# Reciprocals ahead of the next minimum, one mask later, fewer spare products and narrower turns in a fused attention and MoE kernel

## What was changed

On GpSimd the mask of tile 2 moves behind three scalings. On VectorE the reciprocals of head `s - 1` (`total`) move ahead of the minimum of tile 4 of head `s`. TensorE makes one spare product in each place in place of two. The last block of q and k and the block of tile 0 are turned from 64 rows into 64 columns, in place of 128, and so the memset of the unused rows of `raw` falls away.

```diff
--- before.py
+++ after.py
@@ -822,7 +822,7 @@
                 nc.gpsimd.tensor_scalar(part_slot(c)[:, 0], stage[:, c % 4], 1.0, 1.0, ALU.mult, ALU.mult
                                         ).then_inc(s_ohi, 1)
 
-            pool.wait_ge(s_zero, 5)
+            pool.wait_ge(s_zero, 4)
             for s in STEPS:
                 hide(s - 1, 1)
                 hide(s - 1, 0)
@@ -839,10 +839,10 @@
                 if s in X_STEP:
                     add_x(*X_STEP[s])
                 hide(s, 3)
-                hide(s, 2)
                 scale(s - 1, 0)
                 scale(s - 1, 1)
                 scale(s - 1, 2)
+                hide(s, 2)
                 scale(s - 1, 3)
                 scale(s - 1, 4)
 
@@ -1138,7 +1138,6 @@
                 return nc.vector.tensor_tensor(dst, src, hi_part.bitcast(F32), ALU.subtract)
 
             nc.vector.memset(ones, 1.0).then_inc(s_ones, 1)
-            nc.vector.memset(raw[REST:P, :, 4, :, :], 0.0).then_inc(s_zero, 1)
             nc.vector.memset(rawv[REST:P, :, 0, :], 0.0).then_inc(s_zero, 1)
             nc.vector.memset(k2[D:2 * D, :, 1, :].bitcast(F32), 0.0).then_inc(s_zero, 1)
             nc.vector.memset(probs[:, :, 0:P], 0.0).then_inc(s_zero, 1)
@@ -1259,8 +1258,8 @@
                 cut_lo(hid[:, r, 1, 0:w], xp[:, n % 4 // 2, r, 0:w], hid[:, r, 0, 0:w]).then_inc(s_g2lo, 1)
 
             for s in STEPS:
+                total(s - 1)
                 maxima(s, 4)
-                total(s - 1)
                 for c in CUT_STEP.get(s - 1, []):
                     part_lo(c)
                 if s in X_STEP:
@@ -1366,7 +1365,7 @@
         @block.tensor
         def _(pe):
             pe.wait_ge(s_const, 5)
-            pe.wait_ge(s_zero, 5)
+            pe.wait_ge(s_zero, 4)
 
             def qk_turn(h):
 
@@ -1375,8 +1374,9 @@
                 pe.wait_ge(s_raw[h % 3], 64 * (h // 3) + 64)
                 need(pe, s_o, h - 2)
                 for c in range(QT):
-                    both = raw[:, h % 3, c, :, :].rearrange("p a d -> p (a d)")
-                    last = nc.tensor.transpose(flat[:, Q_AT + c * P:Q_AT + (c + 1) * P], both, ident[:, :])
+                    n = P if c < QT - 1 else REST
+                    both = raw[0:n, h % 3, c, :, :].rearrange("p a d -> p (a d)")
+                    last = nc.tensor.transpose(flat[:, Q_AT + c * P:Q_AT + c * P + n], both, ident[0:n, 0:n])
                 last.then_inc(s_qt, 1)
 
             def scores(h, t):
@@ -1409,7 +1409,8 @@
                 need(pe, s_ptlo, {1: TURNS * h, 2: 0, 3: TURNS * h + 1, 4: TURNS * h + 3}[t])
                 if t == 1:
                     pe.wait_ge(s_prob, QT * h + 1)
-                    nc.tensor.transpose(flat[:, t_at(1):t_at(1) + P], probs[:, h % 2, 0:P], ident[:, :])
+                    nc.tensor.transpose(flat[:, t_at(1):t_at(1) + REST], probs[0:REST, h % 2, 0:P],
+                                        ident[0:REST, 0:REST])
                 pe.wait_ge(s_prob, QT * h + t + 1)
                 for kt in range(t + 1):
                     c0 = PCOL[t] + (0 if kt == 0 else START[kt])
@@ -1458,7 +1459,7 @@
                 if g is None:
                     if 0 <= s < VAL_STEP:
                         pe.wait_ge(s_first, 2)
-                        spare_products(2)
+                        spare_products(1)
                     return
                 n, tile, j, kk = early_unit(g)
                 if kk == 0:
```

## The program it belongs to

```python
cum = np.cumsum(np.log(np.clip(f, 0.0001, 1.0)), axis=-1)
decay = cum[:, :, :, None] - cum[:, :, None, :]
scores = np.matmul(q, k.transpose(0, 1, 3, 2)) / np.sqrt(D)
scores = np.where(causal, -1000000000.0, scores + decay)
scores = scores - np.max(scores, axis=-1, keepdims=True)
attn = np.exp(scores)
attn = attn / (np.sum(attn, axis=-1, keepdims=True) + 1e-09)
x = np.matmul(attn, v)                    # then heads side by side: [2304, 512]
x = (1.0 / (1.0 + np.exp(-(x @ w_gate))) * (x @ w_val)) @ w_out
h = x @ w2_in
out = np.where(h > 0.0, h, np.exp(np.minimum(h, 0.0)) - 1.0) @ w2_out
```

## Where the time went without the edit

| | before |
|---|---|
| median of three runs | 1080.52 us |
| profiled execution, own time | 1082.57 us |
| profiled execution, span | 1080.8 us |
| mean granted TensorE clock | 0.995 |
| TensorE matmul busy | 1055.4 us (98%) |
| VectorE busy | 579.5 us (54%) |
| ScalarE busy | 530.1 us (49%) |
| GpSimd busy | 399.2 us (37%) |

### Its profile

One profiled execution on the slowest core, in us unless ns is written; L12 is line 12 of the kernel. 1 busy time (PEld: TensorE's weight loads), 2 busy tenths in 40 slices (PEclk: granted clock), 3 DMA queues, 4 the chain that ended last, 5 costly groups with the idle time before them and its releaser, 6 DMA issues.

```text
span 1080.8 us, 16584 instructions
## 1 busy us (share of the span) xinstructions
PE 1055.4 (98%) x5718; PEld 928.9 (86%) x5718; DVE 579.5 (54%) x1192; ACT 530.1 (49%) x1174; POOL 399.2 (37%) x615
## 2 busy tenths in 40 slices
PE   7999999999999999999999999998998999999998
PEld 6988888888887878888899888998998988888887
DVE  6788777777653643323232244777778764332323
ACT  5777787787772222222222133667666662222222
POOL 4789888777751511000010134544354331000000
PEclk9999999999999999999999999999999999999999
DMA  5777789778743634223130301342333464434423
GB/s 124 180 211 214 159 227 225 198 213 210 201 124 123 211 88 146 69 79 96 49 98 2 117 20 40 98 170 94 132 132 108 148 222 147 137 105 128 136 79 117
DMA packets 148195, 145.36 MB, mean 134 GB/s; under 512 B 66640, under 2 KB 102992, under 8 KB 148112
## 3 DMA queue, kind: packets, MB, share of 16 engines
q1 hardware_dynamic: 147056, 144.04, 46.3%
q10 hardware_dynamic: 1056, 0.26, 0.1%
HBM read 97.00 MB, written 47.26 MB: 133 GB/s over the span
## 4 chain that ended last, share of the span: by engine, by line
PE 82%; DVE 6%; POOL 4%; ACT 3%; issue 2%; DMA 2%; SPq 1%; ACTq 0%; DVEq 0%; POOLq 0%
PE ps L1581 18%; PE ps L1441 16%; PE ps L1443 16%; PE ps L1442 16%; PE ps L1436 4%; PE ps L1417 4%; PE ps L1401 2%; PE ps L1402 2%; DVE wgo L1138 2%; PE ps L1379 2%; PE ps L1454 1%; POOL probs L734 1%; DMA stage<-in_moe_w_out_dram 1%; DVE late_acts L1243 1%; DVE wv L1138 1%
## 5 line engine op out<-in xcount | busy, mean ns | idle before, releaser
L1581 PE MATMUL ps<-wgo,hid 128*128 128x512 f32 x594 | 140.8, 393 | 1.9 <-DVE hid L1138 1.9
L1581 PEld LDWEIGHTS ps<-wgo,hid 128*128 128x128 f32 x594 | 112.5, 190 | 26.0 <-issue 2.2
L1138 DVE TENSOR_TENSOR hid<-xp,hid 128x512 fp32r<-128x512 f32 (+2 forms) x81 | 51.7, 638 | 126.1 <-ACT hid L1036 126.0
L1441 PE MATMUL ps<-acts,wgo 128*128 128x512 f32 (+2 forms) x306 | 110.6, 361 | 4.2 <-DVE late_vbuf L1138 4.2
L1036 ACT CAST hid<-xp 128x512 fp32r<-128x512 f32 (+1 forms) x80 | 46.1, 578 | 137.2 <-PE ps L1581 136.6
L1442 PE MATMUL ps<-acts,wgo 128*128 128x512 f32 (+2 forms) x306 | 110.4, 361 | 0.0
L1443 PE MATMUL ps<-acts,wgo 128*128 128x512 f32 (+2 forms) x306 | 110.3, 361 | 0.0
L1178 DVE CUSTOM_DVE_ANT_0 probs<-ps,decay 128x576 f32<-128x576 f32 (+4 forms) x160 | 74.7, 486 | 59.2 <-PE ps L1402 57.0
L1076 ACT ACTIVATE sig<-ps 128x512 f32<-128x512 f32 (+1 forms) x60 | 33.3, 555 | 142.5 <-PE ps L1443 142.5
L1441 PE MATMUL ps<-acts,wv 128*128 128x512 f32 (+2 forms) x262 | 102.3, 391 | 0.0
L773 POOL TENSOR_TENSOR xp<-xp 128x512 f32<-128x512 f32 (+1 forms) x28 | 35.7, 1276 | 167.2 <-DMA xp<-x_scratch 166.3
(11 more groups left out here) (199 smaller groups left out, 2440.1 us busy)
## 6 DMA issues: line engine op xcount, KB each, us to landing
hidden_scratch<-late_acts SPq DMA_DIRECT2D x96, 192.0 KB, 1.9
decay<-cum_scratch SPq DMA_DIRECT2D x62, 288.0 KB, 4.7
xp<-hidden_scratch SPq DMA_DIRECT2D x64, 256.0 KB, 2.7
xp<-x_scratch SPq DMA_DIRECT2D x48, 256.0 KB, 4.2
x_scratch<-xo SPq DMA_DIRECT2D x64, 144.0 KB, 3.0
val_scratch<-gval SPq DMA_DIRECT2D x36, 256.0 KB, 2.8
vbuf<-val_scratch SPq DMA_DIRECT2D x36, 256.0 KB, 2.7
stage<-in_moe_w_out_dram SPq DMA_DIRECT2D x28, 256.0 KB, 3.8
```

The lines of the kernel that those rows point to most:

```text
L1138: return nc.vector.tensor_tensor(dst, src, hi_part.bitcast(F32), ALU.subtract)
L1441: nc.tensor.matmul(o, w(0), x(0), start=start, stop=False)
L1581: last = nc.tensor.matmul(o, hid[:, n % 2, a, m * P:(m + 1) * P], out2_w(u)[:, lo, :], start=u == 0 and a + lo == 0, stop=u == U2 - 1 and ...
```

## Measured

Slower: a run takes 2.1% more time than it did.

The changed kernel takes 1103.12 us (median of four runs, 1102.68 to 1105.69); the kernel before takes 1081.09 us beside it (four runs, the three above among them). The ratio is 1.0207 with a 95% interval of 1.0186 to 1.0228. The change makes the kernel slower by about 22 us.

A forecast was written before the change was run, and what follows sets the result against it. It took TensorE, then GpSimd, to bound heads 0 to 10 and TensorE alone later: about 6 us there, some 0.4 us from the memset and 1.5 to 2 us from turns, together 8 us, so 1072.5 us, range 1066 to 1079.

The forecast's parts named there:

- The scalings would start 0.4 to 0.9 us earlier, which helps: Attention, heads 0 to 10: with the reciprocal ahead of tile 4's minimum, GpSimd's scalings can start 0.4 to 0.9 us earlier.
- VectorE's delay would be covered by TensorE's products: Attention, VectorE: the minimum of tile 4 comes 0.35 us later, which TensorE's products cover.
- the only limit from head 11 on: Attention from head 11 on: TensorE is without gaps, so only the turns count, 1.5 to 2 us over 21 heads.
- Two turns of 64 columns would each save 0.03 to 0.05 us: Two transposes a head, 128 to 64 columns: each loses 0.03 to 0.05 us, 1.5 to 2 us over 21 heads.
- The memset taken out would give some 0.4 us: Kernel start: the memset taken out ahead of TensorE's first work gives some 0.4 us.
- Halved spare products would give up to 0.89 us a step: Attention, heads 0 to 10: halving takes off 1.33 us, less 0.44 us not won, so at most 0.89 us a step.
- The later mask would free GpSimd: Attention, heads 0 to 10: GpSimd, idle 1.47 us before masking tile 2, is no longer stopped by that mask.
- The rival of the prediction, a falling clock: First eleven heads: halved spare products lower TensorE's clock, some 2 us more each step, 1100 us; slower given 0.07.

## Review

### Why the prediction was wrong

The prediction was 1072.5 us, 8 us faster; the kernel became 22 us slower. The main cause is VectorE's new order, the reciprocals ahead of the minimum of tile 4, which lets GpSimd's scalings start ahead of a subtraction on VectorE and hold it up: 2.99 us in place of 0.87, in 16 steps. The second cause is the narrow turns (64 rows in place of 128, with the memset that they make needless). With both put back the kernel takes 1080.74 us; with the narrow turns alone added, 1090.36 (9.6 more); with the order alone added, 1098.01 (17.3 more); with both, 1103.12 (22.4 more). Together they cost less than their sum, since in 13 of the steps the slower of the two sets the length: 10.45 us by TensorE with the turns, 10.79 us by VectorE with the order, and 10.79 us with both.

**The scalings would start 0.4 to 0.9 us earlier, which helps.** They did start earlier: 0.72 us after ScalarE began its last read of the row sums (54.47 to 55.19), in place of 1.53 us (73.05 to 74.58). That was the harm. In 16 steps VectorE takes the low part of a weight with a subtraction of two operands in SBUF. Before, it followed the start of the reciprocal by 0.10 us and ran ahead of GpSimd's scalings. With the reciprocals ahead of the minimum, 0.76 us of other work lies between the two, GpSimd starts first, and the subtraction lasts 2.99 us in place of 0.87, until GpSimd's whole series (three scalings, the mask, two scalings) is over. Four low parts of x that have no weight ahead of them take 3.0 us too. When only this subtraction was moved back to the place right behind the reciprocals, it took 0.65 us, and the next one with two SBUF inputs, the low part of x, took 2.88 us. That settles it as a wait for GpSimd and not a slow operand. The Trainium skill states this in "SBUF — State Buffer", section "Who interferes with whom": a VectorE instruction with two SBUF inputs contends with a GpSimd instruction that reads SBUF, and the order of issue decides which of them is blocked. The runs agree with both halves, the second by 1.56 us for three scalings that took 1.22 us when they ran first; they add that the loser stayed out for at least four GpSimd instructions in a row. It does not always: before the change the subtraction began while the mask was under way and still came ahead of the scalings, though these followed the mask without a gap. What decides this no run shows.

**VectorE's delay would be covered by TensorE's products.** The prediction counted a minimum of tile 4 that comes 0.35 us later and stopped there. The chain runs on: the low part of the weight (2.99 us in place of 0.87), then the minima of tiles 3 and 2, then the low part of the turned rows, for which the turns of tile 3 wait. The step that failed is that it costed the moved instruction and not the ones behind it. With the order alone added, each of steps 5 to 11 (a low part of a weight in each, spare products in TensorE) took 11.04 us, against 9.62 us before the change. The prediction held TensorE to be the only limit from head 11 on; there the 13 steps with a low part of a weight or of x took 10.79 us, against 10.03.

**Two turns of 64 columns would each save 0.03 to 0.05 us.** The sign was wrong. A chain row of 0.11 us for a matmul of 128 columns was read as time for columns. It is the distance at which weights are loaded, and spare products of 64 columns with 128 rows kept it. That the loads set this distance is argued from here: no run made a load shorter. What a narrow turn does change is its rows: the load of 64-row weights stands behind a gap of 0.17 to 0.19 us, and the full load behind it comes late in turn. With spare products of 64 rows, loads followed each other at 0.11 us within one number of rows, 64 or 128, and at 0.31 us where it changed, in either direction. The two turns of a head cost 0.52 us together, and a projection step went from 9.93 to 10.45 us when TensorE was its limit. The Trainium skill, in "TensorE: Matmul & The Clock Gate", section "The mechanism", says in one line that weight loads overlap matmuls under way only when the row group differs, and in another that a load into the background weight buffer may go ahead too. The traces differ from the first line: with 128 rows on both sides the loads run 0.11 us apart under the matmuls ahead of them, and only where the number of rows changes do they stop.

**The memset taken out would give some 0.4 us.** It did: TensorE's first matmul starts at 3.63 us in the changed kernel and at 4.04 us before and wherever the memset is back.

**Halved spare products would give up to 0.89 us a step.** They gave nothing that shows: with both harmful parts put back, so with halved spare products and the later mask, the ratio to the kernel before is 1.0004 (0.9989 to 1.0019). TensorE was busy for 35.4 of the 36 us from 24 to 60 us, but the spare products themselves made it so. The prediction took off their time and asked only what GpSimd would do next. In one of steps 2 to 4 the low part of the last turned rows ended at 45.30 us, and the products that need it started at 45.45 us:

```profile
44.48 0.82 DVE L1138 TENSOR_TENSOR pt<-ps,pt 128x640 fp32r<-128x640 f32 x1 [0.34 <-ACT pt L940]
...
45.45 0.38 PE L1431 MATMUL ps<-pt,v 128*128 128x64 f32 x2
```

So the filled time behind it was 0.15 us deep, and no change showed in these steps (8.97 us before and with both parts put back). In the steps behind them the time became waits for GpSimd's doubled k and for the turned rows.

**The later mask would free GpSimd.** Alone, against the kernel before, it gave 1.0011 (1.0000 to 1.0022). The minimum of tile 2, and the low part of the turned rows behind it, waited for the mask, and the steps with a low part of a weight and spare products became 0.2 us longer (9.98 in place of 9.77, 9.47 in place of 9.27).

**The rival of the prediction, a falling clock.** It was real but small. In the profiled runs the granted clock fell to half (from 2.4 to 1.2 GHz) for 3.4 us twice between 90 and 120 us in the changed kernel and not in attention in the one before; in the 10 us ahead of each fall TensorE was busy for 7.9 and 7.5 us. At half the clock over 6.8 us, at most 3.4 us of TensorE's work is lost, an estimate, of the 22. The spare products are not shown to be what decides: with them halved and the weights' low part moved ahead, or VectorE's old order, the clock did not fall in attention at all, and the kernels still took 1096.37 and 1090.36 us.

### What to carry to other kernels

Before moving an instruction that releases another engine, look at what the released engine will run beside: here 0.76 us of delay between a reciprocal and a subtraction let GpSimd start first and turned 0.87 us into 2.99 us, 16 times. Time filled with spare work is not a limit: ask for the end of the last real input behind it. And where each matmul has its own weight load, as the turns here, look for what sets the distance between them before counting columns: 64 columns took the same 0.11 us as 128, and each change in the number of rows added some 0.2 us.

### What the runs showed of the hardware

In the changed kernel the subtraction on VectorE waited not for one GpSimd instruction but until a gapless series was over, at least four of them (2.99 us, ended 0.55 us behind the last). Before the change it waited for the mask alone (0.87 us, against 0.65 with no mask under way) and held the first scaling up in turn (0.76 us, against 0.31). The instructions of VectorE that read PSUM and one SBUF operand did not slow down in the same stretch: the minimum of tile 4 took 0.76 us while three scalings ran.

Weights with 64 rows behind weights with 128 rows are loaded some 0.2 us later than weights with 128 rows would be, and those with 128 rows behind them some 0.2 us later again (0.31 us apart in place of 0.11). Among themselves loads with 64 rows are 0.11 us apart. Matmuls of 64 and of 128 columns, each with its own load of 128 rows, both start 0.11 us apart.
